# Chunked attention inside a fused block on one core: values product spread over four quadrants of TensorE, value and query transfers redistributed, first stage's side work shifted

### Which function is being tuned?

```python
scores = scale * np.matmul(q_c, k_c.transpose(0, 1, 2, 4, 3))      # B, H, 9 chunks, 64, 64
attn = np.exp(scores - np.max(scores, axis=-1, keepdims=True))
attn = attn / (np.sum(attn, axis=-1, keepdims=True) + 1e-09)
x = np.matmul(attn, v_c)                                           # then (B, S, H * D)
h = np.maximum(x.transpose(0, 2, 1) @ w_tok1, 0.0) @ w_tok2        # 576 -> 256 -> 576
u = x + h.transpose(0, 2, 1)
x2 = u + np.maximum(u @ w_ch1, 0.0) @ w_ch2                        # 512 -> 1536 -> 512
# then a gated part with a layer norm (w_in, w_spatial, b_spatial, w_out)
```

### What was edited?

1. Scores: the output half is now the chunk's half (tokens lie in their natural order), the input half is the head's parity. The softmax then works on [tokens, 512], for tile 4 on 64 partitions by 512 in place of 128 by 256.
2. Values: the input half is the head's parity, the output half the chunk's, so all four combinations are used (two in tile 4). For this, a value tile is laid out by parity on partitions and is loaded by four transfers (two for tile 4) of 64 partitions in place of one.
3. The wait of SC.t for PV.t-1 on TensorE is gone.
4. ScalarE issues all 16 transfers of a query tile (4 a group); SyncE keeps those of batch 1, tiles 0 to 2. The value tiles 0 and 1 of batch 0 are issued by ScalarE at the very start.
5. Stage 0 has its own table: SC.0 moves from behind group 1 to behind group 4, the others 1 to 3 groups later; UB moves ahead, to groups 1 and 2; `QUERIES` is shifted with them.
6. Channel weights from the third piece on are split behind `up` 2 to 5 in place of `up` 0 to 3.

```diff
     PLAN = {1: "SC.0", 3: "PT.0", 6: "PV.0 SC.1", 8: "PT.1", 9: "PV.1 SC.2", 11: "PT.2",
             12: "PV.2 SC.3", 14: "PT.3", 15: "PV.3 SC.4", 17: "PT.4", 18: "PV.4",
             19: "M.0", 20: "M.1", 21: "UA.0 UA.1", 22: "UA.2 UA.3"}
+
+    REST_0 = {1: "UB.0 UB.1", 2: "UB.2 UB.3"}
+    PLAN_0 = {4: "SC.0", 6: "PT.0", 7: "PV.0 SC.1", 9: "PT.1", 10: "PV.1 SC.2", 12: "PT.2", 13: "PV.2 SC.3", 15: "PT.3",
+              16: "PV.3 SC.4", 18: "PT.4", 19: "PV.4", 20: "M.0 M.1", 21: "UA.0 UA.1", 22: "UA.2 UA.3"}
     REST = {4: "UB.0 UB.1", 5: "UB.2 UB.3"}
...
+        def v_part(b, t, h2, a):
+
+            s0 = t * P + a * CHUNK
+            src = v_in[b, :, s0:s0 + CHUNK, :].rearrange("(g e) s d -> e s g d", e=2)
+            return v_tile(b, t)[h2 * CHUNK:(h2 + 1) * CHUNK, :, a, :], src[h2, :, :, :]
...
-            load_first("q.0 k.0 q.1 k.1 q.2 k.2 v.0 q.3 k.3 v.1")
+            load_first("q.0 k.0 q.1 k.1 q.2 k.2 q.3 k.3")
...
-            load_first("q.4 k.4 v.2 v.3 v.4")
+            load_first("q.4 k.4")
+            for t in range(V_ACT, NT):
+                load_v(0, t, v_first)
...
+            for t in range(V_ACT):
+                for h2 in range(2):
+                    for a in range(rows(t) // CHUNK):
+                        nc.scalar.dma_start(*v_part(0, t, h2, a)).then_inc(v_first[t], DMA)
             act.wait_ge(ident_ready, 2)
...
-            for g0, step, t in ((2, 1, 3), (7, 1, 4), (11, 2, 0), (15, 2, 1), (19, 2, 2)):
...
+            QUERIES = {False: (2, 7, 11, 15, 19), True: (5, 9, 13, 16, 20)}
+            TILES = ((1, 3), (1, 4), (2, 0), (2, 1), (2, 2))
...
-                for z in range(1, 4):
+                for z in range(4):
                     nc.scalar.dma_start(*block_of(qn, q_in, b, t, z, g)).then_inc(q_loaded[t], DMA)
...
-                        if j == 0 and f < NCW - CW_EARLY:
-                            channel_high(CW_EARLY + f)
+                        if j == 0 and CW_EARLY <= f < NCW:
+                            channel_high(f)
...
-                    if kind == "SC" and beside(b, t - 1):
-
-                        pe.wait_ge(side_full, number["PV", b, t - 1])
-                    elif place_ > 0:
+
+                    if place_ > 0 and not (kind == "SC" and beside(b, t - 1)):
 
                         pe.wait_ge(*emptied(in_bank[n][place_ - 1]))
...
-                    for h in range(H):
-                        y, blk, to = h // 2 % 2, h % 2 * 2 + h // 4, h % (H // 2) * D
-                        for a in range(n // CHUNK):
-                            r = slice(a * CHUNK, (a + 1) * CHUNK)
-                            last = nc.tensor.matmul(two[r, h // (H // 2), to:to + D],
-                                                    pt[r, blk, y * CHUNK:(y + 1) * CHUNK], vt[r, h * D:(h + 1) * D],
-                                                    start=True, stop=True)
+                    for g in range(PAIRS):
+                        for e in range(2):
+                            for a in range(n // CHUNK):
+                                r, s = slice(e * CHUNK, (e + 1) * CHUNK), slice(a * CHUNK, (a + 1) * CHUNK)
+                                last = nc.tensor.matmul(two[s, e, g * D:(g + 1) * D], pt[r, g, s], vt[r, g, a, :],
+                                                        start=True, stop=True)
```

More of the change, by code:

```diff
@@ L225, in build @@
         nat, at = {}, ring_at
-        for x in ("q", "k", "v"):
+        for x in ("q", "k"):
             nat[x], at = place(f"{x}_pro", [P, NT, H * D], F32, at)
+        v_pro, at = place("v_pro", [P, NT, PAIRS, 2, D], F32, at)
         q_t_odd, at = place("q_t_odd", [P, PAIRS, P], F32, at)
@@ L386, in prob_tile, with v_tile @@
         def prob_tile(b, t):
-            return prob[:, tile_no(b, t) % 2, :, 0:rows(t)]
-        def v_nat(b, t):
-            return nat["v"][:, t, :] if b == 0 else vn[:, later(b, t) % 2, :]
+            return prob[0:rows(t), tile_no(b, t) % 2, :, :, :]
+        def v_tile(b, t):
+            return v_pro[:, t, :, :, :] if b == 0 else vn[:, later(b, t) % 2, :, :, :]
+        def v_part(b, t, h2, a):
+            s0 = t * P + a * CHUNK
+            src = v_in[b, :, s0:s0 + CHUNK, :].rearrange("(g e) s d -> e s g d", e=2)
+            return v_tile(b, t)[h2 * CHUNK:(h2 + 1) * CHUNK, :, a, :], src[h2, :, :, :]
         def blocks(buf, b, t):
@@ L455, in load_natural, with load_blocks @@
                              src[b, :, t * P:t * P + rows(t), :].rearrange("h s d -> s h d")).then_inc(loaded[t], DMA)
-            def load_blocks(buf, src, b, t, loaded, quarters=range(4)):
-                for z in quarters:
+            def load_blocks(buf, src, b, t, loaded):
+                for z in range(4):
                     for g in range(PAIRS):
@@ L466, in load_q @@
             def load_q(b, t):
-                if later(b, t) >= 2:
-                    sp.wait_ge(q_t_ready, NT + later(b, t) - 1)
-                load_blocks(qn, q_in, b, t, q_loaded, range(4) if b == 1 and t < 3 else range(1))
+                load_blocks(qn, q_in, b, t, q_loaded)
             def load_k(b, t):
@@ L836, in softmax_shift @@
                 dve.wait_ge(side_full, number[job])
[L837 to L840, removed]
+                src = both(job)[0:n, :, SCORES].rearrange("p e (g k) -> p e g k", k=CHUNK)
+                top_ = smax[0:n, t % 2, :].rearrange("p (e g) -> p e g", e=2)
                 nc.vector.reduce_max(top_, src, AX_X).then_inc(score_max, 1)
@@ L937, in _ @@
                         hidden(j, f)
-                    if j == 0 and g == 1:
+                    if j == 0 and g == 3:
                         turn(1, 0)
```

82 lines of the change are left out of this document (39 added, 43 removed).

### What does the profiler show before the change?

One profiled execution on the slowest core, in us unless ns is written; L12 is line 12 of the kernel. 1 busy time (PEld: TensorE's weight loads), 2 busy tenths in 40 slices (PEclk: granted clock), 3 DMA queues, 4 the chain that ended last, 5 costly groups with the idle time before them and its releaser, 6 DMA issues.

```text
span 1286.0 us, 20646 instructions
## 1 busy us (share of the span) xinstructions
PE 1258.1 (98%) x8385; PEld 1081.5 (84%) x8385; DVE 517.7 (40%) x1079; ACT 332.4 (26%) x647; POOL 102.3 (8%) x73
## 2 busy tenths in 40 slices
PE   6889999999999999999999999999999999999998
PEld 5668888888888888888888888888988998998997
DVE  4344244244344343343343222125552562463451
ACT  4422122122122122122122121123332432432332
POOL 1530100100100100100100131003000000000000
PEclk9889999999999999999999999999999999999999
DMA  9443123123213213213210131020210201031002
GB/s 223 119 92 61 31 56 62 37 49 64 58 25 65 60 33 63 54 31 64 55 33 5 34 116 33 33 74 34 75 49 26 74 35 41 3 97 50 1 4 71
DMA packets 224063, 70.34 MB, mean 55 GB/s; under 512 B 200864, under 2 KB 210720, under 8 KB 223968
## 3 DMA queue, kind: packets, MB, share of 16 engines
q1 hardware_dynamic: 174048, 63.38, 19.6%
q10 hardware_dynamic: 49920, 5.63, 2.9%
HBM read 50.05 MB, written 18.87 MB: 54 GB/s over the span
## 4 chain that ended last, share of the span: by engine, by line
PE 94%; SPq 4%; issue 1%; DVE 0%; DMA 0%; ACT 0%; ACTq 0%
PE acc L1213 23%; PE hid L1198 23%; PE acc L1066 15%; PE hid L1066 9%; PE side L1066 9%; PE side L1156 3%; PE side L1075 3%; SPq L460 2%; PE side L1108 2%; PE side L1094 2%; PE side L1140 2%; PE side L1146 1%; PE side L1101 1%; SPq L454 1%; PE side L1104 0%
## 5 line engine op out<-in xcount | busy, mean ns | idle before, releaser
L869 DVE SCALAR_TENSOR_TENSOR hidl<-hid,hidh 128x512 fp32r<-128x512 f32 x108 | 74.5, 690 | 265.0 <-ACT hidh L683 265.0
L1213 PE MATMUL acc<-hidh,w2h 128*128 128x512 f32 x432 | 175.1, 405 | 0.0
L1213 PE MATMUL acc<-hidl,w2h 128*128 128x512 f32 x432 | 169.9, 393 | 0.0
L1213 PE MATMUL acc<-hidh,w2l 128*128 128x512 f32 x432 | 169.9, 393 | 0.0
L683 ACT ACTIVATE hidh<-hid 128x512 fp32r<-128x512 f32 x108 | 64.5, 598 | 298.2 <-PE hid L1198 298.2
L1213 PEld LDWEIGHTS acc<-hidh,w2l 128*128 128x128 f32 x432 | 81.9, 190 | 17.9
L1213 PEld LDWEIGHTS acc<-hidh,w2h 128*128 128x128 f32 x432 | 82.0, 190 | 16.7
L1198 PE MATMUL hid<-uh_a,w1h 128*128 128x512 f32 x240 | 95.7, 399 | 0.0
L1213 PEld LDWEIGHTS acc<-hidl,w2h 128*128 128x128 f32 x432 | 82.1, 190 | 15.3
L1198 PE MATMUL hid<-uh_a,w1l 128*128 128x512 f32 x240 | 93.7, 391 | 0.0
L1198 PE MATMUL hid<-ul_a,w1h 128*128 128x512 f32 x240 | 93.6, 390 | 0.0
(11 more groups left out here) (290 smaller groups left out, 2686.9 us busy)
## 6 DMA issues: line engine op xcount, KB each, us to landing
x2l_raw<-x_scratch SPq DMA_DIRECT2D x32, 256.0 KB, 5.1
out<-out_tile SPq DMA_DIRECT2D x32, 256.0 KB, 2.0
kn<-in_k SPq DMA_DIRECT2D x448, 16.0 KB, 1.9
vn<-in_v SPq DMA_DIRECT2D x28, 256.0 KB, 3.4
qn<-in_q ACTq DMA_DIRECT2D x300, 16.0 KB, 1.9
w1l_raw<-in_moe_w_ch SPq DMA_DIRECT2D x6, 512.0 KB, 7.1
w2l_raw<-in_moe_w_ch SPq DMA_DIRECT2D x6, 512.0 KB, 7.3
qn<-in_q SPq DMA_DIRECT2D x148, 16.0 KB, 1.8
```

Of the source, the lines that this page charges most:

```text
L869: return nc.vector.scalar_tensor_tensor(lo, src, 0.0, hi.bitcast(F32), op0=ALU.max, op1=ALU.subtract)
L1213: last = nc.tensor.matmul(acc[:, c, :], w, x, start=(f == 0 and e == 0), stop=(f == KF - 1 and e == len(ops) - 1))
```

### How long did it take before?

| what | value |
|---|---|
| median of three runs | 1289.06 us |
| the profiled execution, its time | 1287.82 us |
| its span | 1286.0 us |
| TensorE busy | 1258.1 us (98%) |
| VectorE, ScalarE, GpSimd busy | 517.7, 332.4, 102.3 us |
| granted TensorE clock, mean | 0.994 of full speed |
| stage 0 (start of stage 0 to start of stage 1) | 45.3 to 155.8 us |
| stages 1 to 6 | 155.8 to 723.8 us |

### What did the forecast say?

TensorE, busy 98% of the span, was taken as the bound. Stages 1 to 6 give 15.6 us and stage 0 gives 2.5 (-3 to +8): 1289.06 - 18.1 = 1271 us, range 1259 to 1283.

### Faster or slower?

New time over old: 0.9868, so faster.

| | before | after |
|---|---|---|
| median of the comparison (4 runs each) | 1288.91 us | 1272.2 us |
| ratio, 95% interval | | 0.9868 (0.9851 to 0.9885) |
| profiled execution: time, span | 1287.82, 1286.0 us | 1272.55, 1270.7 us |
| start of stage 0 | 45.29 | 46.55 us |
| start of stage 1 | 155.84 | 160.06 us |

A forecast was written before the change was run, and what follows sets the result against it.

The forecast's parts named there:

- the prediction's own signs: Right: PV near 0.6 us, no waiting behind it. Wrong: among others, stage 0 ending before 145 or after 158 us.
- PV with four quadrants, taken as 0.60 us: Stages 1 to 6: PV falls from 1.10 to 0.60 us, having SC's form and record count.
- PV stays as it is: Rival: something other than quadrants sets PV's 1.10 us, the pair saves only 0.09, total 1284.4 us; chance 8%.
- The wait, priced at 0.09 us a pair: Between PV and SC: dropping the wait saves 0.09 us, within the pair's step from 1.88 to 1.29 us.
- Tile 4, SC.4 loses 0.19 and PV.4 gains 0.42: Tile 4, both at 0.65 us on two quadrants: gain 0.23 us a stage, 1.4 in six (-2 to +3).
- The rest of these stages at nothing: Stages 1 to 6: extra softmax columns, ScalarE's fourth transfer a group and SyncE's changed queue cost nothing if covered.
- The rule on PSUM banks: Trainium skill's rule: different row tiles cannot access one PSUM bank at once; old PV would then take 2.1 us.
- the rival that stood on it, 1250.6 us: Old PV's 32 records ran one by one, 2.1 us, and now run at SC's pace: 1250.6 us; chance 1%.
- Stage 0, both old waits vanish: Stage 0: TensorE's waits of 2.83 us for `q_t` and 7.52 us for `prob` both disappear.
- PT.1 at 86.5 with a wait of 8 us: Stage 0: tile 2's queries, issued by SyncE at 82.0, delay VectorE's `turn`; PT.1 waits about 8 us, until 86.5.
- for the prologue I take no shift: Prologue: SyncE's timetable does not move, two value tiles leaving its queue and three becoming ten issues; -2 to +1.5.
- PV.2 1.7, PV.3 0.3, PT.4 1.9 us: Stage 0: TensorE's later waits, PV.2 and PV.3 for values, PT.4 for the softmax behind the last queries.

The follow-up runs named there:

- experiment 1: Changed kernel with PV's head parity as outermost loop, so its first 16 matmuls use one input half, the rest the other: 1281.35 us.
- experiment 2: Changed kernel with SC's wait for the completed PV put back: 1282.1 us.
- experiment 9: Changed kernel with one quarter of each query tile back in SyncE's queue, from batch 1 tile 3 on: 1293.61 us, ratio 1.0034 to the kernel before.
- experiment 7: Changed kernel with value tiles 0 and 1 of batch 0 issued by SyncE again: 1272.9 us.
- experiment 3: Changed kernel with stage 0 following the tables of before, weights still split late: 1272.88 us.
- experiment 6: Changed kernel with the queries of batch 1, tile 2 issued by ScalarE in place of SyncE: 1269.74 us.
- experiment 8: Changed kernel with batch 1 tile 2's queries on ScalarE, batch 0's first values on SyncE, batch 2's first queries a group earlier: 1266.76 us.

### Why was the prediction right, and where it was not?

The time was right, 1271 against 1272.2 us, but by two errors of opposite sign: stages 1 to 6 gave 19.5 us in place of 15.6, and the time up to stage 1 lost 4.2 in place of gaining 2.5, outside the -3 to +8 given for it. That the number fits so well is luck. By the prediction's own signs the first part holds (PV at 0.62 us with no waiting behind it) and the second fails: stage 0 ended at 160.06 us, and an end after 158 was named as a sign of being wrong.

- **PV with four quadrants, taken as 0.60 us**: 0.62. The mechanism holds. Its rival, that PV stays as it is, is excluded by the chain, and experiment 1 shows that PV depends on the order of the quadrants.
- **The wait, priced at 0.09 us a pair**: this is the term that was mis-sized. It was worth 0.36 us a pair and 9.1 us in six stages (experiment 2). I had read off the piece named issue and left SC at 0.69, though without the wait SC's records begin before PV's end, and the chain then counts only 0.47 of them. The pair became 1.09 us, not 1.29, outside the bounds of 0.50 to 0.73 for its gain: it gained 0.79.
- **Tile 4, SC.4 loses 0.19 and PV.4 gains 0.42**: PV.4 gained 0.46 (1.07 to 0.61). SC.4 lost 0.22 with the wait in place (0.68 in experiment 2 against 0.46 before) and nothing without it. The 0.65 us that I gave to both lies near the 0.68 and 0.61 measured.
- **The rest of these stages at nothing**: right, but by a narrower margin than I gave it. VectorE and ScalarE never hold TensorE there. For SyncE I counted "loses 4 query issues and gains 3 value issues of the same kind"; a value issue of 64 partitions takes some 0.62 us in place of 0.43 to 0.47, and experiment 9 shows that 2 us more in a tile go past the end of this queue's cover.
- **The rule on PSUM banks**: the old PV is the row that speaks against it (34 ns a record with two input halves in one bank), and the rival that stood on it, 1250.6 us, did not come. Whether two input halves in one bank are a hazard between PV and SC, which was my reason to keep the wait with the old layout, no run here shows.
- **Stage 0, both old waits vanish**: they did; SC.0 was at 63.6 us with no wait (62.1 forecast), and a new one of 2.19 us stood in front of PV.0. There ScalarE first stood for two weight pieces (1.98 and 1.05 us) and then issued four queries in 2.51 us, with the copy of PT.0 behind them: I had priced these issues by the undisturbed 1.30 us for three.
- **PT.1 at 86.5 with a wait of 8 us**: the wait was 7.93 us and VectorE released it after `turn`, but at 91.70. The queries were issued by 86.85 in place of 82.0. The step that failed is "for the prologue I take no shift": the first queries of batch 1 were issued at 25.90, 3.7 us later than before (22.18), outside my -2 to +1.5, as ten issues for three value tiles took 6.56 us in place of 3.21 for three. The two value tiles behind them cost 2 x (2.58 - 0.47) = 4.2 us in place of 2.8.
- **PV.2 1.7, PV.3 0.3, PT.4 1.9 us**: 0.61, 1.83 and 2.65. I took one lowering of the clock. There were three: a short one behind the 2.19 us at PV.0, which the wait at PT.1 absorbed, the one behind PT.1, and one behind the 2.65 us at PT.4, 4.54 - 2.72 = 1.8 us.
- **Start of stage 0**: 1.3 us later (46.55 against 45.29), where traces with the same instructions differ by 1.4. The eight value issues in ScalarE's queue moved its first work from 0.74 to 6.20 us. I had let the prologue drop out, and in the end it did (experiment 7).

### What carries over to other kernels?

A semaphore wait between two packed groups of small matmuls can cost far more than the gap that the chain shows (here 0.36 us against 0.09): look also at how much of the second group would run beside the first if it followed without a break, and lay data out so that the groups need no wait. Where work is moved between queues, sum the issue time of one tile on each queue against the time in which the tile is consumed; a queue that "mostly waits" has a margin with a number, and here 2 us more in a tile turned a gain of 1.3% into a loss of 0.3%. A stage whose waits are set by one queue's timetable did not get shorter here by moving the waiting work (experiment 3).

### What did the runs show of the hardware that I had not expected?

- Matmul records of two jobs run side by side in the array: with no wait between them SC's records begin 0.17 us before PV's end, and in experiment 1 records of SC start before the last ones of PV. There 0.29 us of a pair depend on the order of the quadrants alone, and so do 0.28 us of PV.4.
- SC.4 takes 0.46 us with four quadrants and 0.46 with two, when nothing separates it from PV.3; behind a wait it takes 0.68 with two.
- A DMA of 64 partitions with 64x4x64 elements takes SyncE 0.62 us to issue (median of 126), one of 128x8x64 took 0.47 (median of 35; 0.43 in the earlier trace rows), though it moves four times as much.
- VectorE's 128x8 operation of 0.17 us took 1.83 and its product of 0.69 us took 2.54 when GpSimd was splitting weights, the first ending with GpSimd's, the second 0.55 us after it (experiment 6). With GpSimd idle the first takes 0.17; a product that starts 0.09 us before GpSimd's split takes its 0.69, and the split takes 2.85 in place of 2.35 (experiment 8).
